# Soft mixture on hidden activations: the first mixture's second product is not formed

## The chip, the cores and the metric

One core of one Trainium2 chip. The time is in device microseconds of one execution of the whole program; lower is better. Three runs of the kernel before took 1011.64 us in the median (1011.3 to 1012.83).

## What is computed

The reference takes 4 x 8 heads of 768 steps and 48 dimensions through a gated linear attention, then 3072 rows of 384 through a mixture of four experts, then through a soft mixture of eight experts with four slots each:

```python
for t in range(S):                                   # attention
    state = f[:, :, t, :, None] * state + np.einsum('bhd,bhe->bhde', k[:, :, t], v[:, :, t])
    y[:, :, t] = np.einsum('bhd,bhde->bhe', q[:, :, t], state)
...
for e in range(4):                                   # first mixture, F = 1024
    h = np.maximum(x @ w1[e], 0.0)
    out += p[:, e:e + 1] * (h @ w2[e])
...
logits = x @ phi                                     # soft mixture, x is out; phi is 384 x 32
d = np.exp(logits - logits.max(0, keepdims=True)); d /= d.sum(0, keepdims=True) + 1e-09
slot_input = d.T @ x                                 # 32 x 384
...                                                  # per expert: relu(slot_input @ v1) @ v2
c = np.exp(logits - logits.max(1, keepdims=True)); c /= c.sum(1, keepdims=True) + 1e-09
return c @ slot_out
```

In the programs the second mixture's weights are called v1 and v2. In the profile's names, buffers that lie in one place or come from one input share a name (raw, v, w, in_moe_w_dram).

## The kernel before

All engines run by lists of steps. `first_stage` (line 48) writes one list from the text `OPENING` and a loop over 32 units of attention, and each engine goes through that list in order and does its own part of each step. A unit is two heads over half a sequence (384 steps): T turns q and k, S makes the scores, P the products k^T v, Y the outputs; C and D make the decay factors of the next quad (four heads, two units), on which VectorE scales k and q. Finished rows go over SP's queue to `x_raw`, and X splits them into a high and a low part.

The first mixture keeps fp32 precision with three fp32r products of high and low parts. `hidden` (lines 1723 to 1725) has 128 columns of w1 as the stationary operand and 384 rows of x as the moving one, so that h comes with F on partitions; ScalarE writes its high part (`relu`, line 1029), VectorE the low part (`h_low`, line 1317). `sums` (lines 1742 to 1744) then multiplies 128 rows of h by w2 (384 columns). Pieces of 9 matmuls (steps h and s) of the first expert fill attention's waits from unit 4 on; the four experts follow in loops, and `take_sums` adds each expert's share to the rows. A piece of h stands ahead of the s piece that needs the previous h, so that no engine waits.

In the last expert the new rows are turned (`turn_rows`, line 1808) and multiplied by phi (`logits`, line 1815), block by block. When the last block is done, the exponentials, the sums over rows (`early_slots_of`, line 1880), the slots' hidden layer (line 1965), its second product (line 1981) and the output (lines 2007 and 2031) follow one another. SP's queue loads v1 and v2 into places that the last expert leaves free, step by step, from line 886 on.

Of the kernel before, what the change touches and what calls it, by code (L numbers as in the profile page):

```python
# [5 lines left out]
F32 = mybir.dt.float32  # L6
# [8 lines left out]


# [4 lines left out]

OPENING = (
# [8 lines left out]
SPLITS = {6: (5, 6), 7: (7,)}  # L43
# [6 lines left out]
SHORT = (6, 7, 14, 22)  # L50


def first_stage(f_tiles):

    steps = []
    for w in OPENING.split():
        number, _, f = w[1:].partition(".")
        steps.append((w[0], int(number), int(f) if f else None))
    begun = sum(1 for step in steps if step[0] in "hs")
    pieces = []  # L60
    for k in range(HALVES - 1):
        pieces.append(("h", k, 0))
        for f in range(1, f_tiles):
            pieces.append(("h", k, f))
            pieces.append(("s", k, f - 1))
        pieces.append(("s", k, f_tiles - 1))
    for u in range(LAG, UNITS + 1):
        n = begun + 4 * (u - LAG) - sum(1 for w in SHORT if w < u)
        if u == UNITS:
            last = pieces.index(("h", HALVES - 2, f_tiles - 1))  # L70
            steps += pieces[n:last]
            steps += [(kind, HALVES - 1, None) for kind in "EFX"]
            steps += pieces[last:]
            break
        m = u // 2
        steps.append(("T", u, None))
        steps.append(pieces[n])
# [6 lines left out]
        for f in SPLITS.get(u, ()):  # L84
            steps.append(("W", f, None))
        steps.append(pieces[n + 1])
        if u % PER_HALF == 0:
            steps += [(kind, u // PER_HALF - 1, None) for kind in "EFX"]
# [7 lines left out]
        steps.append(pieces[n + 2])  # L96
        if u % PER_HALF == PER_HALF - 1:
            steps.append(("Y", u, None))
        if u not in SHORT:
            steps.append(pieces[n + 3])  # L100
        if splits:
            steps.append(("M", m + 2, None))
    steps.append(("h", HALVES - 1, 0))
# [10 lines left out]
def build(nc, q, k, v, f_logit, probs, w1, w2, phi, v1, v2, out, y_slow):  # L114
# [13 lines left out]
    QUADS = UNITS // 2  # L128
    assert B * 2 == HALVES and H == 2 * PER_HALF and QUADS == HALVES * H // QH
    STEPS = first_stage(FT)  # L130
# [24 lines left out]
    w1_hi = at("w1_hi", [P, FT, KT, P], F32R, r_w)
    w1_lo = at("w1_lo", [P, FT, KT, P], F32R, r_w + W1_PART)
    w2_hi = at("w2_hi", [P, FT, DM], F32R, r_w + 2 * W1_PART)
    w2_lo = at("w2_lo", [P, FT, DM], F32R, r_w + 2 * W1_PART + W2_PART)
    raw1 = at("raw1", [P, KT, F], F32, r_raw)
    raw2 = at("raw2", [P, FT, DM], F32, r_raw + W1_PART)  # L160
    x2 = at("x2", [P, NT * DM], F32, r_x2)
    h_hi = at("h_hi", [P, 2, BLK], F32R, r_h)
    h_lo = at("h_lo", [P, 2, BLK], F32R, r_h + 2 * BLK * 4)
    x2v = x2[:].rearrange("p (i d) -> p i d", i=NT)


    x_raw = at("x_raw", [P, KT, BLK], F32, r_x2 + (NT - BT) * DM * 4)

    o = r_x + 2 * X_PART
    raw1_0 = at("raw1_0", [P, KT, F], F32, o)
    raw2_0 = at("raw2_0", [P, FT, DM], F32, o + W1_PART)
    second = [o + W1_PART + W2_PART]
    end_of_second = r_x + (HALVES - 1) * X_HALF


    WIN = 64
    first = [r_raw]

    TS = 4
    EQ = 8
    DE = D // EQ
    SR = H * EQ
    SLOW_PART = 3 * TS * D * 4 + 2 * D * DE * 4 + 2 * TS * DE * 4

# [8 lines left out]
    kd = [small_at(first, f"kd{i}", [P, BT, QH, WIN]) for i in range(2)]  # L195
    qd = [small_at(first, f"qd{i}", [P, BT, QH, WIN]) for i in range(2)]
    v_in = [small_at(first, f"v_in{i}", [P, BT, QC]) for i in range(2)]
    v_in.append(at("v_in2", [P, BT, QC], F32, r_x2 + NT // 2 * DM * 4))
    late_slot = [r_x2 + (NT - 2 * BT) * DM * 4]
    k_in = [small_at(first, "k_in0", [P, BT, QC]), small_at(late_slot, "k_in1", [P, BT, QC])]  # L200
    q_in = [small_at(first, "q_in0", [P, BT, QC]), small_at(late_slot, "q_in1", [P, BT, QC])]
    assert late_slot[0] <= r_x2 + (NT - BT) * DM * 4
    r_logs = [first[0]]
    f_in = [small_at(first, "f_in0", [P, BT, QC])]
    total_hi = [small_at(first, "total_hi0", [P, QC], F32R)]
    assert first[0] <= r_raw + W1_PART + W2_PART

    late_x = [r_x + (HALVES - 1) * X_HALF + SLOW_PART]  # L210
    log_hi = small_at(late_x, "log_hi", [P, BT, QC], F32R)
# [3 lines left out]

    free = [r_free]

    def small(name, shape, dt=F32):
        n = 1
        for s_ in shape[1:]:  # L220
            n *= s_
# [1837 lines left out]
```

## Time and profile before

| what | value |
|---|---|
| median of three runs | 1011.64 us |
| profiled execution: span from first to last instruction | 1009.0 us |
| what lies around the span (median less span) | 2.6 us |
| TensorE busy | 992.5 us |
| VectorE, ScalarE, GpSimd busy | 356.3, 285.4, 125.0 us |
| moved by DMA | 67.06 MB |

The profiled execution's own time is its span of 1009.0 us with what lies around it, some 1011.6 us. An engine's busy time is the union of its instructions. Matmuls overlap, so a matmul's length (0.33 us) is not its price: the distance between two starts is. Where an engine waits, the profile names the instruction that let it go.

### The profile page before, as it was taken

Reading aid. Unit: us, or ns where it says so; the run is one execution under the profiler, and the core shown is the slowest. Engines: PE = TensorE matmul, PEld = TensorE weight load, DVE = VectorE, ACT = ScalarE, POOL = GpSimd, SP = SyncE. Lnnn points to the kernel's source line nnn. Section 1 sums busy time; section 2 is a strip of 40 time slices with the busy share of each in tenths; the row PEclk is TensorE's granted clock in tenths of the full one; section 3 lists DMA queues with packets and bytes.
Section 4 is the critical chain, followed back from the end, with each engine's and each line's share of the span. In section 5 each row is a group of like instructions: output and inputs, shape, how many; then the busy total and the mean of one; then the engine's idle time right before and its main releaser. Section 6 shows DMA issues by size and latency. Waiting matters only on the chain.

```text
span 1009.0 us, 18103 instructions
## 1 busy us (share of the span) xinstructions
PE 992.5 (98%) x7076; PEld 944.0 (94%) x7076; DVE 356.3 (35%) x778; ACT 285.4 (28%) x607; POOL 125.0 (12%) x147
## 2 busy tenths in 40 slices
PE   8999999999999999999999999999999999999995
PEld 6899999999999999999999999999999999999952
DVE  6665646555543222222222222222222222222433
ACT  6553443343323311111123111111231222222322
POOL 3541221122101500000014000000230000000010
PEclk9999999999999999999999999999999999999998
DMA  9763333432303110000002100000030004011595
GB/s 189 190 109 67 67 74 68 91 66 60 78 13 137 57 70 1 0 0 0 1 1 88 36 0 0 0 0 0 0 124 2 2 1 168 20 62 63 205 340 208
DMA packets 131187, 67.06 MB, mean 66 GB/s; under 512 B 106928, under 2 KB 126896, under 8 KB 131120
## 3 DMA queue, kind: packets, MB, share of 16 engines
q1 hardware_dynamic: 126480, 63.87, 22.9%
q10 hardware_dynamic: 4640, 2.31, 0.8%
q8 instruction: 41, 0.67, 0.3%
q14 instruction: 26, 0.21, 0.1%
HBM read 56.72 MB, written 4.72 MB: 61 GB/s over the span
## 4 chain that ended last, share of the span: by engine, by line
PE 94%; DVE 2%; SPq 1%; DMA 1%; ACT 1%; issue 0%; POOL 0%; DVEq 0%; ACTq 0%
PE ph L1723 14%; PE po L1742 13%; PE po L1744 13%; PE po L1743 13%; PE ph L1725 13%; PE ph L1724 13%; PE pair L1671 2%; PE pc L1699 2%; PE pc L1705 2%; PE pair L1681 1%; PE ph L1965 1%; PE po L1981 1%; PE pair L1653 1%; PE pair L1657 1%; PE pair L1808 1%; PE pc L1815 1%
## 5 line engine op out<-in xcount | busy, mean ns | idle before, releaser
L1317 DVE SCALAR_TENSOR_TENSOR h_lo<-ph,h_hi 128x384 fp32r<-128x384 f32 x256 | 142.6, 557 | 501.3 <-ACT h_hi L1029 500.1
L1029 ACT ACTIVATE h_hi<-ph 128x384 fp32r<-128x384 f32 x256 | 126.0, 492 | 508.1 <-PE ph L1725 508.0
L1723 PE MATMUL ph<-xT,w_hi 128*128 128x384 f32 (+1 forms) x768 | 263.5, 343 | 0.5 <-POOL w_lo L703 0.5
L1742 PE MATMUL po<-w_hi,h_hi 128*128 128x384 f32 x768 | 259.9, 338 | 0.1
L1725 PE MATMUL ph<-xT,w_lo 128*128 128x384 f32 (+1 forms) x768 | 257.1, 335 | 0.0
L1724 PE MATMUL ph<-xT,w_hi 128*128 128x384 f32 (+1 forms) x768 | 257.0, 335 | 0.0
L1744 PE MATMUL po<-w_hi,h_lo 128*128 128x384 f32 x768 | 257.0, 335 | 0.0
L1743 PE MATMUL po<-w_lo,h_hi 128*128 128x384 f32 x768 | 256.8, 334 | 0.0
L1723 PEld LDWEIGHTS ph<-xT,w_hi 128*128 128x128 f32 x768 | 144.2, 188 | 6.1 <-issue 5.3
L1742 PEld LDWEIGHTS po<-w_hi,h_hi 128*128 128x128 f32 x768 | 144.2, 188 | 2.3 <-issue 1.5
L1724 PEld LDWEIGHTS ph<-xT,w_hi 128*128 128x128 f32 x768 | 144.4, 188 | 0.0
L1743 PEld LDWEIGHTS po<-w_lo,h_hi 128*128 128x128 f32 x768 | 144.3, 188 | 0.0
L1744 PEld LDWEIGHTS po<-w_hi,h_lo 128*128 128x128 f32 x768 | 144.2, 188 | 0.0
L1725 PEld LDWEIGHTS ph<-xT,w_lo 128*128 128x128 f32 x768 | 144.1, 188 | 0.0
L702 POOL TENSOR_TENSOR w_lo<-raw,w_hi 128x384 fp32r<-128x384 f32 x32 | 32.9, 1028 | 447.8 <-ACT w_hi L1034 447.7
L1225 DVE TENSOR_TENSOR masked<-pair,causal 128x768 f32<-128x768 f32 x30 | 28.7, 957 | 51.7 <-PE pc L1705 40.9
L703 POOL TENSOR_TENSOR w_lo<-raw,w_hi 128x384 fp32r<-128x384 f32 x32 | 33.2, 1037 | 0.0
L1699 PE MATMUL pc<-masked,v_in 128*48 128x128 f32 x360 | 33.0, 275 | 0.0
L994 ACT ACTIVATE yT<-pc 128x384 f32<-128x384 f32 x30 | 14.7, 490 | 62.9 <-PE pc L1705 62.9
L1345 DVE SCALAR_TENSOR_TENSOR x<-po,pn,x 128x384 f32 (+1 forms) x48 | 26.7, 612 | 13.4 <-PE po L1744 13.4
L1671 PEld LDWEIGHTS pair<-qT,kT 64*128 64x128 f32 x360 | 22.4, 187 | 7.5 <-issue 6.7
L1671 PE MATMUL pair<-qT,kT 64*128 64x128 f32 x360 | 28.2, 289 | 0.2 <-DVE kT L1218 0.2
(305 smaller groups left out, 743.1 us busy)
## 6 DMA issues: line engine op xcount, KB each, us to landing
v<-in_moe_w_dram SPq DMA_DIRECT2D x12, 1536.0 KB, 9.7
raw<-in_moe_w_dram SPq DMA_DIRECT2D x6, 1536.0 KB, 8.6
q_in<-in_q_dram SPq DMA_DIRECT2D x48, 96.0 KB, 2.7
v_in<-in_v_dram SPq DMA_DIRECT2D x48, 96.0 KB, 2.6
k_in<-in_k_dram SPq DMA_DIRECT2D x47, 96.0 KB, 2.6
f_in<-in_f_logit_dram SPq DMA_DIRECT2D x43, 96.0 KB, 2.6
v<-in_moe_w_dram SPq DMA_DIRECT2D x6, 576.0 KB, 4.6
x_raw<-yT SPq DMA_DIRECT2D x46, 72.0 KB, 2.2
```

Of the source, the lines that this page charges most:

```text
L702: g.tensor_tensor(w1_lo[:, f], raw_a[:, :, c], w1_hi[:, f].bitcast(F32), ALU.subtract)
L703: g.tensor_tensor(w2_lo[:, f, :], raw_b[:, f, :], w2_hi[:, f, :].bitcast(F32), ALU.subtract).then_inc(w_lo_done, 1)
L1029: a.activation(h_hi[:, f % 2, :], ph[f % 2][:, 0:BLK], ACT.Relu).then_inc(h_hi_done, 1)
L1317: d.scalar_tensor_tensor(out=h_lo[:, f % 2, :], in0=ph[f % 2][:, 0:BLK], scalar=0.0, in1=h_hi[:, f % 2, :].bitcast(F32), op0=ALU.max, op1= ...
L1671: mm = t.matmul(banks[:, hh, cols], kT[s][rows, cols], qT_of(u)[rows, cols], start=True, stop=True)
L1699: mm = t.matmul(bank[WIN * hh:WIN * hh + D, cols], v_in[v_of(m)][:, c, head * D:(head + 1) * D], masked_of(u)[:, hh, c, :], start=True, st ...
L1723: t.matmul(bank, wh, xh, start=(kk == 0), stop=False, skip_group_check=True)
L1724: t.matmul(bank, wh, xl, start=False, stop=False, skip_group_check=True)
L1725: mm = t.matmul(bank, wl, xh, start=False, stop=(kk == KT - 1), skip_group_check=True)
L1742: t.matmul(bank, hh, w2_hi[:, f, :], start=(f == 0), stop=False, skip_group_check=True)
L1743: t.matmul(bank, hh, w2_lo[:, f, :], start=False, stop=False, skip_group_check=True)
L1744: mm = t.matmul(bank, hl, w2_hi[:, f, :], start=False, stop=(f == FT - 1), skip_group_check=True)
```

## The change

Since x = sum of p h w2 over the experts, the logits are the sum of (p h) (w2 phi), and the slot inputs are (d^T (p h)) w2. The new kernel never makes x. A chunk is 128 tokens by 512 of the 4096 hidden columns; a tile of 128 tokens has 8 chunks, and there are 24 tiles. Steps of the new list:

- t, p, v (eight chunks of w2, units 4 to 7): 12 transposes of w2, its product with phi in 12 calls, one transpose back. w2 is loaded for that, and again at the end.
- x, w, H (`hidden`): 128 tokens of x are now stationary and 512 columns of w1 move, so h comes with tokens on partitions. VectorE's `h_take` does max(h, 0) * p in one pass.
- I (`hidden_turn`): four transposes of a chunk of h; ScalarE copies them (`f_copy`).
- J (`add_logits`): four calls per chunk add its part of the logits, in pairs of chunks.
- a, b, c, d: once per tile, the logits are turned and summed over their four column groups, the running maximum is taken, the exponentials are made and turned, and d^T h is made for 8 chunks in two groups and added to `acc` on VectorE, after scaling `acc` by the change of the maximum.
- At the end: `acc` is turned, multiplied by w2, and the soft mixture goes on as before.

All of w1, split, stays in SBUF, so there is one pass over the tokens. Attention's steps are kept; after unit 31 the rest of the chunks follows.

```diff
-HALVES, UNITS, PER_HALF = 8, 32, 4
-LAG = 6
-...
-SHORT = (6, 7, 14, 22)
+FILL = {
+    6: ("t4 v2 p3", "t5 v3 p4 w0", "t6 v4 p5", "", ""),
+    7: ("t7 v5 p6 w1", "v6 p7 w2", "v7", "1", "1"),
+    8: ("2", "2", "2", "", "2"),
+    9: ("2", "2", "2", "1", "1"),
+}
+USUAL = (("1", "2", "2", "", "1"), ("1", "2", "1", "1", "1"))
...
+def chunk_steps(n):
+    steps = []
+    if n < CHUNKS - 3:
+        steps.append(("w", n + 3, None))
+    for kk in range(3):
+        steps.append(("H", n, kk))
+        if kk == 1 and n % CHUNKS == 2 and n >= 10:
+            steps.append(("a", n // CHUNKS - 1, None))
+        if kk == 0 and n % CHUNKS == 3 and n >= 11:
+            steps.append(("b", n // CHUNKS - 1, None))
+        if kk == 0 and n % CHUNKS == 4 and n >= 12:
+            steps.append(("c", n // CHUNKS - 1, None))
+        if kk == 0 and n % CHUNKS in (5, 6) and n >= 13:
+            steps.append(("d", n // CHUNKS - 1, n % CHUNKS - 5))
+    if n:
+        steps.append(("I", n - 1, None))
+    if n % 2 and n >= 3:
+        steps += [("J", n - 3, None), ("J", n - 2, None)]
...
 # SP
+            def load_w2(e):
+                sp.dma_start(w2_raw[e][:], w2_dram[e]).then_inc(w2_in[e], 16)
+            def load_w(c):
+                if 3 <= c < 3 + E:
+                    sp.wait_ge(w2T_filled, KT * PARTS * (c - 2))
...
+                if u == 2:
+                    load_w2(2)
+                if u == 3:
+                    load_w2(3)
+                    load_w(0)
+                if u == 5:
+                    load_w(3)
+                    load_w(4)
...
+            sp.wait_ge(h_filled, begin + 1)
+            load_w2n(E - 1)
+            for e in range(E2 - 1):
+                sp.wait_ge(h_filled, begin + e + 2)
+                load_v1(e)
+            sp.wait_ge(acc_filled, 2 * TILES)
+            load_v1(E2 - 1)
+            load_v2(0)
+            sp.wait_ge(pe_c, PE_AT["slots", 0])
+            for e in range(1, 5):
+                load_v2(e)
+            for e in range(5, E2):
+                sp.wait_ge(pe_c, PE_AT["first", e - 5])
+                load_v2(e)
...
 # VectorE
+            def h_take(n):
+                i, c = divmod(n, CHUNKS)
+                dve.wait_ge(h_filled, n + 1)
+                ...
+                d.tensor_scalar(h_tok[n % RING][:], h_bank[n % 3][:], 0.0, pn[:, i, e:e + 1], ALU.max,
+                                ALU.mult).then_inc(h_taken, 1)
...
 # TensorE
-            def sums(e, b, half, f, s):
-                ...
+            def hidden(n, kk):
+                ...
+                    at_least(pe, f_taken, n - 2)
+                t.matmul(bank, xh, w_hi[c][:, kk, :], start=(kk == 0), stop=False)
+                t.matmul(bank, xl, w_hi[c][:, kk, :], start=False, stop=False)
+                mm = t.matmul(bank, xh, w_lo[c][:, kk, :], start=False, stop=(kk == KT - 1))
+            def hidden_turn(n):
+                pe.wait_ge(h_taken, n + 1)
+                for j in range(FJ):
+                    mm = t.transpose(h_bank[n % 3][:, j * P:(j + 1) * P], h_tok[n % RING][:, j * P:(j + 1) * P], ident[:])
+            def add_logits(n):
+                pe.wait_ge(f_taken, n + 1)
+                for j in range(FJ):
+                    mm = t.matmul(l_bank[SLOTS * j:SLOTS * (j + 1), 0:P], w2phi[:, c, SLOTS * j:SLOTS * (j + 1)],
+                                  fT[n % F_RING][:, j, :], start=(c == 0), stop=(c == CHUNKS - 1))
+            def slots_add(i, g):
+                pe.wait_ge(d_done, i + 1)
+                at_least(pe, acc_done, 2 * i + g)
+                for j in range(4):
+                    n = CHUNKS * i + 4 * g + j
+                    mm = t.matmul(c_bank[SLOTS * j:SLOTS * (j + 1), :], d_tok[i % 2][:], h_tok[n % RING][:], start=True, stop=True)
```

TensorE in the first mixture, outside attention. Before, at the end of a block of the last expert (w1_hi, w2_hi and their low parts are the split weights, xT the rows, po the sums):

```order
L1742 MATMUL po<-w2_hi_52,h_hi_57 128x384
L1743 MATMUL po<-w2_lo_53,h_hi_57 128x384
L1744 MATMUL po<-w2_hi_52,h_lo_58 128x384
L1834 MATMUL pair<-ident_78,logitT_119 128x96
L1723 MATMUL ph<-xT_49,w1_hi_50 128x384
L1724 MATMUL ph<-xT_49,w1_hi_50 128x384
L1725 MATMUL ph<-xT_49,w1_lo_51 128x384
```

and now, at the end of chunk 5 and the beginning of chunk 6 of a tile (L1692 is `hidden_turn`, L1704 `add_logits`, L1725 `slots_add`):

```order
L1684 MATMUL po<-w_hi_54,x_lo_94 128x512
L1685 MATMUL po<-w_lo_62,x_hi_90 128x512
L1692 MATMUL ph<-ident,h_tok_76 128x128 x4
L1704 MATMUL po<-fT_88,w2phi 32x128 x4
L1704 MATMUL po<-fT_86,w2phi 32x128 x4
L1683 MATMUL ph<-w_hi_55,x_hi_90 128x512
L1684 MATMUL ph<-w_hi_55,x_lo_94 128x512
L1685 MATMUL ph<-w_lo_63,x_hi_90 128x512
L1725 MATMUL po<-h_tok_81,d_tok_123 32x512
L1725 MATMUL po<-h_tok_82,d_tok_123 32x512
L1725 MATMUL po<-h_tok_83,d_tok_123 32x512
L1725 MATMUL po<-h_tok_84,d_tok_123 32x512
```

The second product's matmuls are gone; between the products of the hidden layer stand transposes and products on 32 columns of the array.

SP's queue at the start, before (raw_0 are pieces of the first expert's weights, k_in_70 and q_in_72 quads 1 and 3): first from the load of quad 2's k to unit 0's rows, then at unit 3 (L740 with quad 3's k, L766 with its q).

```order
L740 DMA k_in_69<-in_k_dram 128x4x48 x3
L734 DMA raw_0_60<-in_moe_w_dram 128x3x256
L735 DMA raw_0_61<-in_moe_w_dram 128x2x384
L745 DMA x_raw<-yT_98 48x384 x2
L766 DMA q_in_71<-in_q_dram 128x4x48 x3
L772 DMA v_in_68<-in_v_dram 128x4x48 x3
```

```order
L740 DMA k_in_70<-in_k_dram 128x4x48 x3
L734 DMA raw_0_60<-in_moe_w_dram 128x3x256
L735 DMA raw_0_61<-in_moe_w_dram 128x2x384
L766 DMA q_in_72<-in_q_dram 128x4x48 x3
L728 DMA f_in_73<-in_f_logit_dram 128x4x48 x3
```

Now at the same places (w_raw of 128x8x384 is an expert's w2, of 128x3x512 a chunk of w1; units 0 to 2, then unit 3):

```order
L745 DMA k_in_146<-in_k_dram 128x4x48 x3
L783 DMA w_raw_98<-in_moe_w_dram 128x8x384
L751 DMA x_raw<-yT_161 48x384 x2
L771 DMA q_in_147<-in_q_dram 128x4x48 x3
L778 DMA v_in_180<-in_v_dram 128x4x48 x3
L870 TENSOR_LOAD slow_flag
L870 ISA x2
L783 DMA w_raw_99<-in_moe_w_dram 128x8x384
```

```order
L783 DMA w_raw_101<-in_moe_w_dram 128x8x384
L791 DMA w_raw_65<-in_moe_w_dram 128x3x512
L745 DMA k_in_181<-in_k_dram 128x4x48 x3
L771 DMA q_in_182<-in_q_dram 128x4x48 x3
L738 DMA f_in_148<-in_f_logit_dram 128x4x48 x3
```

Whole experts of w2 now stand among and ahead of attention's inputs; a third one is loaded between the two pieces shown.

SP's queue at the end of the new program (w_2 and w_3 are w2 of the third and the fourth expert, v_n of 128x3x1024 is v1 of expert n, of 128x8x384 its v2), two pieces; between them stand the v1 loads of experts 1 to 5, alike:

```order
L914 DMA w_2_185<-in_moe_w_dram 128x8x384
L914 DMA w_3_186<-in_moe_w_dram 128x8x384
L917 DMA v_0_187<-in_moe_w_dram 128x3x1024
L917 DMA v_1_188<-in_moe_w_dram 128x3x1024
L917 DMA v_2_189<-in_moe_w_dram 128x3x1024
```

```order
L917 DMA v_6_193<-in_moe_w_dram 128x3x1024
L917 DMA v_7_194<-in_moe_w_dram 128x3x1024
L920 DMA v_0_195<-in_moe_w_dram 128x8x384
L920 DMA v_1_196<-in_moe_w_dram 128x8x384
L920 DMA v_2_197<-in_moe_w_dram 128x8x384
```

The load of w_3 waits for the first chunk of the last tile, and five more v2 loads close the row. Before, v1 was loaded during the whole last expert, and three of the v2 during its last block.

## Rows read from the trace of the kernel before

**Rows 1.** The page's head, its part 1 for TensorE, and the granted clock in 40 slices.
```profile
span 1009.0 us, 18103 instructions
PE 992.5 (98%) x7076; PEld 944.0 (94%) x7076; DVE 356.3 (35%) x778; ACT 285.4 (28%) x607; POOL 125.0 (12%) x147
...
PEclk9999999999999999999999999999999999999998
```

**Rows 2.** Busy time by stage (us): each engine with instructions, granted clock, DMA share, GB/s.
```profile
0.00:65.60 65.60, 61.38 (x570) 51.90 (x570) 40.93 (x102) 37.26 (x83) 30.16 (x44) 1.00 0.79 169
65.60:297.20 231.60, 231.53 (x2038) 216.18 (x2037) 129.84 (x319) 88.20 (x199) 44.34 (x54) 1.00 0.34 69
...
20.00:25.00 5.00, 5.00 (x88) 4.09 (x86) 4.20 (x14) 4.05 (x9) 4.13 (x5) 1.00 0.77 173
25.00:30.00 5.00, 4.88 (x30) 3.87 (x26) 2.30 (x4) 2.08 (x6) 3.92 (x5) 1.00 0.38 100
30.00:35.00 5.00, 4.46 (x39) 3.79 (x39) 3.51 (x8) 3.42 (x9) 0.00 (x0) 1.00 0.64 144
35.00:40.00 5.00, 5.00 (x47) 4.42 (x45) 3.75 (x9) 3.04 (x7) 1.81 (x2) 1.00 1.01 246
...
400.00:500.00 100.00, 100.00 (x578) 99.96 (x577) 24.40 (x45) 15.76 (x32) 0.00 (x0) 1.00 0.00 0
...
955.00:985.00 30.00, 29.59 (x388) 16.84 (x390) 11.56 (x36) 6.76 (x16) 2.78 (x2) 1.00 0.99 347
...
970.00:975.00 5.00, 5.00 (x94) 2.87 (x87) 0.92 (x5) 0.47 (x1) 0.00 (x0) 1.00 1.06 374
```

**Rows 3.** TensorE in order of time around unit 7's turn: start, length (us), line, count.
```profile
53.72 0.25 PE L1637 MATMUL pc<-log_hi,causal_r 128*128 128x192 f32 x1
53.81 0.28 PE L1638 MATMUL pc<-log_lo,causal_r 128*128 128x192 f32 x1
...
55.33 0.34 PE L1744 MATMUL po<-w_hi,h_lo 128*128 128x384 f32 x1
55.51 0.49 PE L1653 MATMUL pair<-ident,qd 128*128 128x128 f32 x3
55.83 0.49 PE L1657 MATMUL pair<-ident,kd 128*128 128x128 f32 x3
...
56.69 0.33 PE L1723 MATMUL ph<-xT,w_hi 128*128 128x384 f32 x1
```

**Rows 4.** TensorE in order of time around the logits of a block in the last expert.
```profile
788.52 0.34 PE L1744 MATMUL po<-w_hi,h_lo 128*128 128x384 f32 x1
788.79 0.86 PE L1815 MATMUL pc<-x2T,phi_sb 128*32 128x128 f32 x18
...
790.22 0.34 PE L1723 MATMUL ph<-xT,w_hi 128*128 128x384 f32 x1
```

**Rows 5.** The chain that ended last, after the last mixture matmul: start, length (us).
```profile
958.33 0.18 PE po L1744
...
966.93 0.85 PE pair L1942 x6
...
968.20 6.66 PE ph L1965 x120
...
981.35 9.21 PE po L1981 x112
```

**Rows 6.** Groups by line and shape: count, busy us, mean ns, idle before.
```profile
L1207 DVE TENSOR_TENSOR qd<-qd,q_in 128x384 f32<-128x384 f32 x16 | 10.6, 664 | 0.7 <-DMA q_in<-in_q_dram 0.6
L1548 DVE TENSOR_TENSOR cR_lo<-po,cR_hi 128x512 fp32r<-128x512 f32 x1 | 0.7, 681 | 0.0
...
L1029 ACT ACTIVATE h_hi<-ph 128x384 fp32r<-128x384 f32 x256 | 126.0, 492 | 508.1 <-PE ph L1725 508.0
```

**Rows 7.** SP's queue in order of time, and the page's part 6 for q.
```profile
33.00 1.57 SPq L766 DMA_DIRECT2D q_in<-in_q_dram  x3
...
q_in<-in_q_dram SPq DMA_DIRECT2D x48, 96.0 KB, 2.7
```

More of the change, by code:

```diff
@@ L14 @@
 P = 128
+P = 128
 SAFE_EXP = 2.3e17
@@ new lines, in first_stage, with split_x, chunks, fill @@
+def first_stage():
+    total = TILES * CHUNKS
+    steps = []
+    halves = [1]
+    split = [0]
+    begun = [0]
+    def split_x(tile_done):
+        while split[0] < TILES and split[0] // 3 < halves[0] and split[0] < tile_done + X_RING:
+            steps.append(("x", split[0], None))
+            split[0] += 1
+    def chunks(count):
+        for n in range(begun[0], min(begun[0] + count, total)):
+            steps.extend(chunk_steps(n))
+            if n % CHUNKS == CHUNKS - 1:
+                split_x(n // CHUNKS + 1)
+        begun[0] = min(begun[0] + count, total)
+    def fill(what):
+        for w in what.split():
+            if w.isdigit():
+                chunks(int(w))
+            else:
+                steps.append(token(w))
+    for w in OPENING.split():
+        if w == "X0":
+            split_x(0)
+        else:
+            steps.append(token(w))
+    for u in range(LAG, UNITS):
@@ L75, in first_stage @@
         m = u // 2
+        p = FILL.get(u, USUAL[u % 2])
         steps.append(("T", u, None))
-        steps.append(pieces[n])
+        fill(p[0])
         if u % 2 and m + 2 < UNITS // 2:
@@ L193, in small_at @@
         return at(name, shape, dt, a)
[L195 to L201, printed above, removed]
@@ L393, in build @@
         y_final = sem("y_final")
-        y_redone = [sem(f"y_redone{k}") for k in range(HALVES)]
         sp_past = sem("sp_past")
@@ L1751, in _, with combine @@
+            def combine(part):
+                if part == 1:
+                    pe.wait_ge(c_exp, 1)
+                    pe.wait_ge(y_taken, UNITS)
+                    turn_combine(0)
+                if part == 2:
+                    pe.wait_ge(c_copied, 1)
+                    for i in range(DIRECT):
+                        mm = t.transpose(bST[:, i * P:(i + 1) * P], c_rep[:, i].rearrange("p r s -> p (r s)"), ident[:])
+                    mm.then_inc(r_turned, 1)
             pe.wait_ge(zeroed, 1)
@@ L1959, in first_product @@
+            assert step(mm) == PE_AT["slots", 0]
+            pe.wait_ge(fold_made, 2)
+            pe.wait_ge(act_c, A_SLOTS)
+            for kk in range(KT):
+                mm = t.matmul(po[2][:, kk * SLOTS:(kk + 1) * SLOTS], slot_sb[:, kk * P:(kk + 1) * P],
+                              fold[:, 0:SLOTS], start=True, stop=True)
+            assert step(mm) == PE_AT["slotsT", 0]
             def first_product(x):
```

1354 lines of the change are left out of this document (561 added, 793 removed), and 2 rows, old and new, of the table OPENING.

## The prediction

> **What bounds the kernel now.** I read the page's head first, then busy time by stage, then single stretches of the order of time on TensorE, and last the chain of waits at the end. The head says that TensorE is busy for 992.5 of 1009.0 us at full granted clock [rows 1]. The stages say where: the reader should see 100.00 of 100 us busy between 400 and 500 us, with 578 matmuls in it, so one 384-column matmul of the first mixture every 0.173 us, and VectorE and ScalarE at a quarter and less [rows 2]. So there the length of TensorE's instruction stream is the time. 4608 such matmuls take 4608 x 0.173 = 797 us, half of them (399 us) the second product. Two ends are bound otherwise: before unit 8 (first transpose at 65.6 us) the DMA engines are busy for 0.79 of the time, and from 35 to 40 us wholly [rows 2]; after the last mixture matmul (starting at about 958.2) a chain of dependent steps runs to 1009.0, 50.8 us in all [rows 5].
>
> The profiled span is 1009.0 us and the runs' median 1011.64; I make the sum on the span and add the 2.6 us around it. A difference under 0.2% (2 us) counts as none.
>
> **Prices, from rows.** 192-column matmuls start 0.09 us apart where 384-column ones start 0.173 apart [rows 2, 3]: the stream costs 0.45 ns per column. A 512-column one then takes 0.173 + 128 x 0.00045 = 0.231 us. Bounds: 0.222 (a fixed part of 0.02 in the 0.173) to 0.24.
> Six transposes between mixture matmuls: from the start of the matmul before (55.33) to the fourth after them (56.69) are 1.36 us, less 4 x 0.173 leaves 0.67, so 0.11 each [rows 3].
> fp32 products on 32 columns of the array leave two records a call, and the sets of different column groups run side by side: 120 records, 30 sets of four, take 6.66 us with 256 columns (0.22 a set), 28 sets with 384 columns 9.21 us (0.33) [rows 5]. By that slope a set of 128 costs 0.11, of 512 0.43.
> Going into and out of such products costs more: 18 records (six sets of 128, 0.66) between mixture matmuls lengthen the stream from 788.52 to 790.22 by 1.70 - 4 x 0.173 = 1.01 us, so 0.34 us for the change of shape in and out [rows 4].
>
> **The loop.** It runs 24 tiles of 8 chunks, 192 in all.
> - Hidden layer: 1728 matmuls of 512 columns replace 2304 of 384: 1728 x 0.231 = 398.5 against 398.6. Nothing is won here. The Trainium skill, TensorE: Matmul & The Clock Gate, section Back-to-back issue gap, gives columns / 2.4 + 2.5 ns; that makes 216 ns of 512 columns and a sum 26 us lower. For 384 it makes 162.5 ns where the trace has 173, so I keep the row.
> - Second product: gone, -399 us. Gone with it the turned rows and logits of the last expert: 72 transposes (7.9) and 8 logit groups of 1.0, some 16 us ahead of the end.
> - Turning h: 768 transposes x 0.11 = 84.5.
> - Logits by w2 @ phi: 96 pairs of chunks, four sets and one change of shape: 96 x (0.44 + 0.34) = 75.3.
> - Slot inputs: 48 groups of two 512-column sets, each with a change of shape: 48 x (0.86 + 0.34) = 58.
> - Turning logits and exponentials: four fp32 records near the six of 0.85 us in the tail [rows 5], 0.6, and one transpose: 24 x 0.72 = 17.3. Bounds 0.5 to 1.1 each.
> Together 633.6 us, 3.30 per chunk, or 26.4 per tile.
> VectorE and ScalarE get a 512-column pass per chunk each. The nearest rows are 0.68 us (128x512 out of PSUM on VectorE) and 0.49 (384 columns, ScalarE) [rows 6]; with sums and small steps about 1.1 and 0.7 of 3.30 us. A chunk's transposes stand behind the next chunk's nine matmuls, which cover 2.1 us plus the previous transposes' 0.44; the pass with its 0.33 us of matmul latency needs 1.1. So I cost it nothing; without that cover it is 1.1 us per chunk.
>
> **The start.** Before unit 8 the new order adds eight w2 chunks, 12 transposes (1.32), six sets with a change of shape (1.0) and one transpose (0.12) each, 19.5 us, and two chunks (4.6 until unit 8); it drops 12 pieces of 9 matmuls (18.7). The loads weigh more. On SP's queue four w2 loads of 1.57 MB and one w1 chunk of 0.79 now stand ahead of q(3), where two pairs of 0.79 stood: 5.5 MB more, 14.7 us at the 374 GB/s that weights moved at between 970 and 975 us, with the engines full (347 over 955 to 985). From 20 to 35 us the engines had 0.23, 0.62 and 0.36 of 5 us free, 6 us; so q(3), which landed at about 38 (issued from 33.00 on, 2.7 to land), lands 8.7 later, near 47 [rows 2, 7]. VectorE's four scalings of quad 3 wait for it (at most 0.66 each [rows 6]) and stand ahead of its copy for the first w2 chunk, so TensorE goes on at 50. Then come seven more turns of w2, the eight products and eight transposes back (18.1), 2.8 units of attention (11.2) and the 4.6: 33.9 us. k(4) and q(4) are now loaded behind two w1 chunks after unit 5's rows have gone out, about 10.5 us later with six issues, while TensorE has 6 us of work until it needs a copy queued behind them on VectorE: 6.5 with the scalings. Unit 8 starts at 90.4, 24.8 later than before. Bounds: 71 (all loads hidden) and 98.
>
> **Attention from unit 8 on** keeps its instructions: 231.6 us for 23 units less 810 matmuls make 3.98 us each [rows 2], 24 of them 95.5. From here k and q of the next quad have two chunks (6.6 us) of cover where they need some 8.7; VectorE then waits a us or two, which TensorE's next chunk hides.
>
> **The end.** After the last hidden matmul the last tile's turn, logits, exponential and sums run bare, then accT, w2 and the turn of the slots: about 17.8 us of links like those of the tail now (ScalarE and VectorE passes of 0.5 to 0.7, latencies of 0.35). From the first v1 product on the code is the old one: 22.4 us to the last second product and 18.4 after it [rows 5]. But the weights come late: from chunk 185 on, 17 loads of 1.57 MB stand on SP's queue, of which most were home before. 17 x 4.2 us = 71.2, begun 22 us before the last hidden matmul ends, are through 49.2 after it; then the last second product (1.3) and 18.4: 69, against 50.8 now. Bounds: 58.6 (no load late) to 75 (347 GB/s).
>
> **Sum.** 90.4 + 95.5 + (633.6 less 4.6 before unit 8 and 4.4 in the end = 624.6) + 0.8 for seven transposes of the combine weights + 69 = 880.3; with 2.6 around it **883 us**. Against now: +24.8 at the start, -172 in the middle, +18 at the end.
>
> **The rivals.**
> - The loads at the start are hidden. For it: 6 us free just before, SP far ahead. Against: 0.79 busy and three full stretches. Unit 8 at 71: 864 us. Chance 0.12.
> - A change of shape costs twice 0.34. For it: the only such rows go from full-width fp32r products to 32 columns and back, here transposes stand directly before. Against: six sets in 0.86 us leave little room. 152 changes in the loop and start x 0.34 = 52: 935 us. Chance 0.17.
> - **Slower than now**: the pass on VectorE isn't hidden, because attention's masks and scalings stand ahead of it in VectorE's queue or PSUM banks come free late, and TensorE waits at every chunk's transposes. It decides from (1009.0 - 880.3) / 192 = 0.67 us per chunk on; a bare pass costs 1.1, so 883 + 211 = 1094. For it: three engines hand each chunk round, and each must be on time, where ScalarE had 508 us to spare between its passes [rows 6]. Against: 2.5 us of cover for 1.1. Chance 0.04.
> - The clock falls from 2.4 to 1.2 GHz in the loop, because transposes and narrow products take the place of dense ones: 720 us would become 1440, and a fifth of that loss already cancels the gain; all of it 1600 us. Against: 1.00 granted from 65.6 to 297.2 us, with attention's transposes and narrow products in it [rows 2], and only at the very end less [rows 1]. Chance 0.01. The Trainium skill, TensorE: Matmul & The Clock Gate, section Part 4: PE-mode transpose, says that transposes do not count as activity; by it this rival would come in the w2 stage first; no row of this profile shows it.
> That the second product stays after all can be left out: none of its matmuls is in the new order.
>
> **How the numbers follow.** Forecast 0.66, the others 0.12, 0.17, 0.04, 0.01. Faster: 0.66 + 0.12 + 0.17 = 0.95; slower 0.05; within 0.2% nothing. The range reaches from the first rival with half of what a matmul of 0.222 us would save (15.6; 855) to the second (936). The forecast's own range, from the bounds of matmul, start and end, is 862 to 905.
>
> **What would show it.** Hidden matmuls 0.231 us apart; a tile every 26.4 us after attention; unit 8's transposes at 90; waits of TensorE near 45 to 50 us and before w2 chunk 7; DMA full from the last tile to some 49 us after it, with TensorE waiting for v2 loads in the second products. Wrong it is if TensorE shows a wait at each chunk, if the granted clock leaves 1.00 in the loop, or if the stretch without attention runs at other than 3.3 us per chunk.

## The result, and the profile after

The changed kernel takes **895.3 us** (median of 4 runs, 892.63 to 896.79) against 1011.47 us beside it (1010.73 to 1012.83): 0.885 of the time before, 95% interval 0.8832 to 0.8869. The prediction was 883 (855 to 936). The profiled execution spans 893.6 us; 1.7 us lie around it.

The page's head, TensorE's busy time and the granted clock, as [rows 1]:

```profile
span 893.6 us, 17304 instructions
...
PE 832.3 (93%) x7079; PEld 613.8 (69%) x7079; DVE 370.8 (41%) x793; ACT 261.5 (29%) x539; POOL 88.1 (10%) x91
...
PEclk9788899999999999999999999999999999999798
```

TensorE is still the bound, but no longer everywhere: before it was idle for 16 us of its span, now for 61. The idle time lies at the two ends, where the DMA engines are mostly busy (0.85 of the time and more, but 0.32 and 0.57 from 60 us to unit 8) and the clock dips. Busy time by stage (columns as in [rows 2]):

```profile
20.00:40.00 20.00, 13.41 (x126) 11.23 (x126) 6.65 (x20) 7.08 (x16) 4.01 (x5) 0.79 0.95 262
40.00:60.00 20.00, 10.96 (x121) 9.44 (x122) 8.46 (x21) 7.22 (x16) 0.00 (x0) 0.70 0.94 270
60.00:80.00 20.00, 16.23 (x245) 13.81 (x243) 9.01 (x25) 11.96 (x25) 7.18 (x6) 1.00 0.32 107
80.00:107.40 27.40, 16.75 (x158) 13.81 (x159) 12.14 (x19) 10.94 (x18) 12.71 (x6) 0.75 0.57 162
...
681.00:818.60 137.60, 137.60 (x998) 99.39 (x987) 49.81 (x92) 31.33 (x63) 0.00 (x0) 1.00 0.25 92
818.60:893.60 75.00, 47.59 (x541) 23.32 (x539) 14.92 (x35) 11.93 (x25) 2.77 (x2) 0.85 0.85 309
```

From 107.4 us (unit 8) to 818.6 (the last hidden matmul) TensorE waits once, for 0.2 us, and the clock stays whole; all of the change's parts per chunk lie there. In order of time on TensorE, the middle of the last full tile:

```profile
804.25 0.39 PE L1684 MATMUL ph<-w_hi,x_lo 128*128 128x512 f32 x1
804.48 0.39 PE L1685 MATMUL ph<-w_lo,x_hi 128*128 128x512 f32 x1
804.71 0.60 PE L1692 MATMUL ph<-ident,h_tok 128*128 128x128 f32 x4
805.24 0.64 PE L1704 MATMUL po<-fT,w2phi 128*32 128x128 f32 x16
805.81 0.50 PE L1683 MATMUL po<-w_hi,x_hi 128*128 128x512 f32 x1
806.15 0.39 PE L1684 MATMUL po<-w_hi,x_lo 128*128 128x512 f32 x1
...
809.00 0.40 PE L1685 MATMUL ph<-w_lo,x_hi 128*128 128x512 f32 x1
809.33 1.07 PE L1725 MATMUL po<-h_tok,d_tok 128*32 128x512 f32 x8
810.32 0.50 PE L1683 MATMUL ph<-w_hi,x_hi 128*128 128x512 f32 x1
```

Hidden matmuls start 0.23 us apart. Four transposes (L1692) and a pair's logits (L1704) put 806.15 - 804.48 - 2 x 0.23 = 1.21 us between two of them; four transposes alone cost 0.44 at the chunks without logits, so the pair costs 0.77. The slot group (L1725) puts 810.32 - 809.00 - 0.23 = 1.09 us between two of them, and the matmul after the next comes 0.1 later than usual, as behind the logits (806.15 - 805.81 = 0.34): 1.2 us in all.

The waits of TensorE, summed (waited for, by whom, total us, times, longest):

```profile
PE ph L1650 <- DVE w2T L1318: 14.0, 3, 10.2
PE pair L1599 <- DVE kT L1212: 11.5, 2, 11.3
PE po L1854 <- DMA v<-in_moe_w_dram: 9.4, 4, 2.7
PE pair L1599 <- ACT kT L1002: 3.0, 1, 3.0
...
PE pair L1732 <- ACT logit L1136: 1.7, 1, 1.7
...
PE po L1704 <- ACT fT L1052: 0.3, 1, 0.3
```

None of them is in the loop: the 0.3 us for ScalarE's turned h is a single wait, after the last hidden matmul. The loop's one wait of 0.2 us is for VectorE's `acc`. Against the sum of the prediction: unit 8 at 107.4 instead of 90.4 (+17.0); from there to the last hidden matmul 711.2 instead of 720.9 (-9.7); the end 75.0 instead of 69 (+6.0). So each end has a cost that the sum didn't have, and the loop is a little cheaper. The runs below ask for the cause of each.

### The profile page after: what moved, and what is told of

Same layout as the page of the kernel before. It is cut to its first block, busy times and chain, and to the rows that moved or that the text cites. A ratio compares the mean times of both kernels' runs of the same rounds, so it can differ in the third digit from the quotient of the medians.

```text
span 893.6 us, 17304 instructions
## 1 busy us (share of the span) xinstructions
PE 832.3 (93%) x7079; PEld 613.8 (69%) x7079; DVE 370.8 (41%) x793; ACT 261.5 (29%) x539; POOL 88.1 (10%) x91
## 4 chain that ended last, share of the span: by engine, by line
PE 85%; SPq 6%; DMA 3%; DVE 2%; issue 1%; ACT 1%; DVEq 0%; ACTq 0%
PE ph L1683 12%; PE ph L1685 10%; PE ph L1684 10%; PE ph L1692 6%; PE po L1704 6%; PE po L1683 6%; PE po L1725 5%; PE po L1685 5%; PE po L1684 5%; PE po L1692 3%; PE pair L1599 3%; PE pc L1627 2%; DMA v<-in_moe_w_dram 2%; PE pc L1633 2%; SPq L745 2%; PE pair L1581 1%
## 5 line engine op out<-in xcount | busy, mean ns | idle before, releaser
L1052 ACT ACTIVATE fT<-ph 128x512 f32<-128x512 f32 x128 | 76.5, 597 | 326.4 <-PE ph L1692 326.4
L1683 PE MATMUL ph<-w_hi,x_hi 128*128 128x512 f32 x384 | 168.2, 438 | 0.0
L1685 PE MATMUL ph<-w_lo,x_hi 128*128 128x512 f32 x384 | 151.4, 394 | 0.0
L1684 PE MATMUL ph<-w_hi,x_lo 128*128 128x512 f32 x384 | 150.9, 393 | 0.0
L1332 DVE TENSOR_SCALAR h_tok<-ph,pn 128x512 f32<-128x512 f32 x128 | 96.0, 750 | 87.0 <-PE ph L1685 86.2
L1683 PEld LDWEIGHTS ph<-w_hi,x_hi 128*128 128x128 f32 x384 | 72.4, 189 | 47.1 <-issue 36.9
L1683 PE MATMUL po<-w_hi,x_hi 128*128 128x512 f32 x192 | 84.4, 440 | 0.0
L1684 PEld LDWEIGHTS ph<-w_hi,x_lo 128*128 128x128 f32 x384 | 72.9, 190 | 8.6
L1692 PE MATMUL ph<-ident,h_tok 128*128 128x128 f32 x512 | 76.6, 272 | 0.0
L1685 PE MATMUL po<-w_lo,x_hi 128*128 128x512 f32 x192 | 75.7, 394 | 0.0
L1684 PE MATMUL po<-w_hi,x_lo 128*128 128x512 f32 x192 | 75.2, 392 | 0.0
L1692 PEld LDWEIGHTS ph<-ident,h_tok 128*128 128x128 f32 x512 | 63.6, 140 | 16.7
L1704 PE MATMUL po<-fT,w2phi 128*32 128x128 f32 x1536 | 62.1, 279 | 0.3 <-ACT fT L1052 0.3
L1725 PE MATMUL po<-h_tok,d_tok 128*32 128x512 f32 x384 | 52.9, 623 | 1.4 <-DVE acc L1362 1.2
L1704 PEld LDWEIGHTS po<-fT,w2phi 128*32 128x32 f32 x1536 | 36.1, 109 | 16.7 <-issue 16.1
L1599 PE MATMUL pair<-qT,kT 64*128 64x128 f32 x360 | 29.7, 300 | 14.5 <-DVE kT L1212 11.5
```

The source lines that it names most:

```text
L1052: a.activation(fT[n % F_RING][:].rearrange("p j t -> p (j t)"), h_bank[n % 3][:], ACT.Copy).then_inc(f_taken, 1)
L1332: d.tensor_scalar(h_tok[n % RING][:], h_bank[n % 3][:], 0.0, pn[:, i, e:e + 1], ALU.max, ALU.mult).then_inc(h_taken, 1)
L1599: mm = t.matmul(banks[:, hh, cols], kT[s][rows, cols], qT_of(u)[rows, cols], start=True, stop=True)
L1683: t.matmul(bank, xh, w_hi[c][:, kk, :], start=(kk == 0), stop=False)
L1684: t.matmul(bank, xl, w_hi[c][:, kk, :], start=False, stop=False)
L1685: mm = t.matmul(bank, xh, w_lo[c][:, kk, :], start=False, stop=(kk == KT - 1))
```

## The experiments

Each is an edit of the changed kernel, whose own time is 895.3 us. Single executions differ at the two ends: among the eight profiles whose start is the changed kernel's, unit 8 begins between 104.4 and 110.6 us, and unchanged ends took 74.2 to 77.9 us. So a few us of a total decide nothing; the verdicts rest on stretches and rows.

### A bare VectorE pass (the slower rival's price)

```
-    if n:
-        steps.append(("I", n - 1, None))
+    steps.append(("I", n, None))
```

> Each chunk's transposes stand directly behind its own nine matmuls instead of behind the next chunk's, so TensorE has nothing to do while VectorE passes h. Theory (the pass is hidden in the changed kernel by order alone, and bare it costs the 1.1 us that the slower rival of the prediction is priced at): 192 x 1.1 = 211 us more, 1095 to 1115 us, slower than the kernel before; TensorE waits for h once per chunk. Rival A (part of it is covered, by the queue of TensorE or because VectorE reads the bank early): under 0.67 us a chunk, under 1020. Rival B (a gap in every chunk lowers the granted clock as the waits at the start did, 0.70 to 0.79 there): 1150 us or more with a granted clock under 0.9 in the loop.

Measured: **1103.2 us**, 207.9 more, slower than the kernel before. The waits:

```profile
PE ph L1691 <- DVE h_tok L1331: 116.2, 128, 1.6
PE po L1691 <- DVE h_tok L1331: 54.0, 64, 0.8
```

192 waits, one per chunk, 170.2 us together; the stretch from unit 8 to the last hidden matmul is 208.8 us longer, 1.09 per chunk. Theory holds, both rivals fall: the granted clock stays at 1.00 in this loop too, with a gap of 0.8 to 0.9 us in every chunk. So the changed kernel wins only because its order puts nine matmuls of the next chunk in front of the transposes.

### One w2 load instead of four (the bytes at the start)

```
-                sp.dma_start(w2_raw[e][:], w2_dram[e]).then_inc(w2_in[e], 16)
+                if e == 0:
+                    sp.dma_start(w2_raw[3][:], w2_dram[e]).then_inc(w2_in[e], 16)
...
-                        mm = t.transpose(... w2_raw[e][...] ...)
+                        mm = t.transpose(... w2_raw[3][...] ...)
```

> Only one of the four w2 matrices is loaded at the start and every turn reads it, so the combined phi matrices of three experts are those of the first: 4.72 MB fewer on SP's queue before the loads of quad 3, and TensorE's instructions as they were. Theory (the start is late because k, q of quad 3 and unit 3's rows wait behind w2): 4.72 MB at 374 GB/s are 12.6 us; q(3) lands near 41 instead of 53.3 us, unit 8 begins at 92 to 97 instead of 107.4, the wait of some 10 us before the last w2 chunk stays (k(4), q(4) still stand behind two w1 chunks), and the time is 880 to 886 us. Rival (TensorE's longer stream and the hand-over of w2 between three engines set the start, and the loads are only beside it): unit 8 at 104 or later, 891 us or more.

Measured: **886.7 us**, 8.6 less, with unit 8 at 98.4. The wait before unit 4's scores shrinks from 11.3 to 3.7 us; the one before the last w2 chunk stays (10.0). The loads do delay the start; by less than the expectation said (unit 8 at 92 to 97), although q(3) lands at 42.3 us, near the 41 expected.

### The same loads in another order

```
+                if u == 1:
+                    next_kq(3)
                 if u == 3:
+                    next_gates(4)
+                    load_v(3)
+                    load_w2(2)
                     load_w2(3)
                     load_w(0)
                 if u == 4:
+                    next_gates(5)
+                    next_kq(4)
                     load_w(1)
```

(`load_v(4)` goes to u == 5, ahead of the w1 chunks, and the old places of these loads are skipped.)

> The same instructions and bytes; on SP's queue k, q of quad 3 go right behind unit 1's rows, the gates and v of the next quad ahead of w2(2), w2(3) and the first w1 chunk, and the gates, k and q of quad 4 ahead of w1 chunks 1 and 2. Theory (it is the place in the queue, not the bytes): the waits before unit 4's scores (11.3 us) and before the last w2 chunk (10.2) go and a few us at the first w2 turns with them; unit 8 begins at 84 to 92 us instead of 107.4 and the time is 873 to 881 us. Rival (the bytes as a whole are late, so another load is missed instead, w2(2), w2(3) or the w1 chunks): unit 8 at 102 or later, 889 us or more.

Measured: **885.5 us** (880.4 to 887.8; 0.874 of the kernel before, 0.8712 to 0.8767), unit 8 at 98.4, between the two accounts. The wait of 10.2 before the last w2 chunk falls to 2.7, so that one was k(4) and q(4) behind two w1 chunks, and the place in the queue alone cures it. But unit 4's scores still wait 11.0 us, although q(3) lands at 42.4 us instead of 53.3. The waits, and VectorE in order of time before the copy that is waited for:

```profile
PE pair L1601 <- DVE kT L1214: 11.2, 2, 11.0
...
PE ph L1652 <- DVE w2T L1320: 5.0, 3, 2.7
```

```profile
44.13 1.50 DVE L1295 TENSOR_TENSOR x_lo<-x_raw,x_hi 128x384 fp32r<-128x384 f32 x3 [9.79 <-ACT x_hi L1035]
45.66 0.56 DVE L1214 COPY kT<-pair 128x384 f32<-128x384 f32 x1
```

The copy of unit 4's k stands on VectorE behind the low halves of x, these wait for ScalarE's high halves, and those for unit 3's rows, which are read back into x_raw over the same queue as the weights (they landed at 43.5 us). The first attempt at the theory had the wrong load: it isn't q(3) that stops TensorE first but the rows.

### That order, and x and quad 3's scalings later

```
-    "... B3.0 B3.1 X0 T4 A3.0 S4 P4 A3.1 Z3.0 Z3.1 t0 Y4 T5 t1 p0 G4 S5 ..."
+    "... B3.0 B3.1 T4 A3.0 S4 P4 A3.1 t0 Y4 X0 T5 t1 Z3.0 Z3.1 p0 G4 S5 ..."
```

(k and q of quad 3 go further up as well, ahead of w2(1).)

> The other order of the loads, with k, q of quad 3 now ahead of w2(1), and the order of work at the start changed with it: the halves of x of the first half (which need unit 3's rows) are made after unit 4's scores and the first w2 turn, and quad 3's scalings after the second w2 turn, so that no copy for TensorE stands behind them on VectorE. Theory (with the loads alone, unit 4's scores still waited 11.0 us, now for the rows of unit 3 through VectorE's queue): unit 4's scores at 37 to 40 instead of 46 to 47 us, unit 8 at 84 to 92, 871 to 880 us. Rival (the wait only moves to the next instruction that needs w2 or the rows): unit 8 at 96 or later, 883 us or more.

Measured: **882.3 us**, 13.0 less; unit 4's scores at 36.9, unit 8 at 92.75, a little over the range of the theory and under the rival's. The longest of the remaining waits of TensorE:

```profile
PE ph L1651 <- DVE w2T L1319: 7.2, 2, 4.5
```

The wait of 11 us is gone (0.8 us in two waits is left); 4.5 us are back later, before the fourth w2 chunk, because VectorE's copy for the third now stands behind a mask, the states and the shares of the experts. Order alone, with every byte and instruction of the changed kernel, brings back 14.6 of the 17.0 us that the start cost more than predicted, between these two profiles (11.7 to 17.8 against the eight named above).

### Logits chunk by chunk, and by fours

Chunk by chunk:

```
-    if n % 2 and n >= 3:
-        steps += [("J", n - 3, None), ("J", n - 2, None)]
+    if n >= 2:
+        steps.append(("J", n - 2, None))
```

> Logit products chunk by chunk instead of for two chunks together: the same 768 products, in 191 groups instead of 96. Theory (every change of the array's shape into 32-column products and back costs about 0.33 us): 95 x 0.33 = 31 us more, 926 us, and a group of one chunk lengthens the stream by 0.55 us. Rival (the 0.77 us of a pair are the price of its instructions, 0.385 a chunk however they are grouped): 895 us, within 3.

Measured: **929.0 us**, 33.7 more: 27.6 between unit 8 and the last hidden matmul, 3.2 by a later unit 8 and 2.9 in the end, both within what single executions differ by. TensorE in order of time:

```profile
834.66 0.39 PE L1685 MATMUL ph<-w_lo,x_hi 128*128 128x512 f32 x1
834.89 0.60 PE L1692 MATMUL ph<-ident,h_tok 128*128 128x128 f32 x4
835.42 0.43 PE L1704 MATMUL po<-fT,w2phi 128*32 128x128 f32 x8
835.77 0.50 PE L1683 MATMUL po<-w_hi,x_hi 128*128 128x512 f32 x1
836.11 0.40 PE L1684 MATMUL po<-w_hi,x_lo 128*128 128x512 f32 x1
```

836.11 - 834.66 - 2 x 0.23 - 0.44 = 0.55 us for one chunk's logits, as expected. Two singles less one pair are 2 x 0.55 - 0.77 = 0.33 us: the price of going into such products and out once, which this document calls a change of the array's shape. Whether the shape makes it, the step from fp32r to fp32 products or the first load of narrow weights, no run separates. (95 x 0.33 would be 31; directly before attention's scores or outputs a chunk's logits cost 0.35 instead of 0.55.)

By fours:

```
-    if n % 2 and n >= 3:
-        steps += [("J", n - 3, None), ("J", n - 2, None)]
+    if n % 4 == 1 and n >= 5:
+        steps += [("J", n - b, None) for b in (5, 4, 3, 2)]
...
-RING, F_RING, X_RING = 13, 3, 4
+RING, F_RING, X_RING = 13, 4, 4
```

(l_sb and dT share ones_f's place, and three small tiles share others', to make room for the fourth fT.)

> Logit products of four chunks together (a ring of four turned h instead of three; the room comes from small tiles that now share memory): 48 changes of shape fewer. The single groups cost 33.7 / 95 = 0.355 us per change. Theory: 48 x 0.35 = 17 us less, 878 us (875 to 882). Rival (ScalarE's copy of the fourth turned h now waits for the products that free its place, and TensorE waits for it in turn): 885 or more, with waits of TensorE for turned h.

Measured: **887.1 us**, 8.2 less, at the rival's number but not for its reason: the waits show none for turned h. TensorE in order of time around one group of four:

```profile
787.42 0.39 PE L1691 MATMUL po<-w_lo,x_hi 128*128 128x512 f32 x1
...
788.18 1.08 PE L1710 MATMUL po<-fT,w2phi 128*32 128x128 f32 x32
...
789.53 0.39 PE L1690 MATMUL ph<-w_hi,x_lo 128*128 128x512 f32 x1
```

789.53 - 787.42 - 2 x 0.23 - 0.44 for the transposes between are 1.21 us for four chunks: with 0.55 for one and 0.77 for two that makes 0.22 a chunk and 0.33 a group. A tile without attention takes 25.5 instead of 26.2 us, two changes of shape fewer, and from unit 8 to the last hidden matmul 12.1 us are gone. That is less than the theory's 17: its 0.35 a change came from a total of which 6.1 us lay at the two ends, and directly before attention's outputs a pair had cost only 0.58 instead of 0.77. But unit 8 begins 1.4 us later, and the end takes 77.4 us instead of 75.0. The chain of waits there, after the last v2 load (start, length, count):

```profile
861.97 2.82 PE po L1860 x16
...
867.00 1.28 PE ph L1879 x4
868.28 1.53 PE po L1879 x6
```

and the same steps in the changed kernel:

```profile
873.30 1.53 PE po L1854 x16
...
876.44 0.71 PE ph L1873 x4
877.14 1.05 PE po L1873 x6
```

The same instructions take up to 1.84 times as long. The granted clock is 0.50 from 859 to 869 us in this run, the lower of its two levels (1.2 and 2.4 GHz), after the waits for v2; in the changed kernel it is 1.00 from 838 to 884 us, through the same waits. In all these steps take 8.65 instead of 5.70 us, and those 3 us are no part of the edit.

### Slot products beside the logits

```
-        if kk == 0 and n % CHUNKS in (5, 6) and n >= 13:
-            steps.append(("d", n // CHUNKS - 1, n % CHUNKS - 5))
...
+    if n % CHUNKS in (5, 7) and n >= 13:
+        steps.append(("d", n // CHUNKS - 1, n % CHUNKS // 2 - 2))
```

> The two groups of slot products of a tile are issued directly behind a logit pair (at the ends of chunks 5 and 7) instead of inside chunks 5 and 6: the same instructions, 48 changes of shape fewer, less the few that were neighbours already. Theory: 48 x 0.33 = 16 us less, 877 to 882 us; the tile without attention takes 25.5 instead of 26.2 us. Rival (the slot products have other operands than the logit products, and going from one to the other costs as much as coming from full width): 895 us, within 3. A third outcome: the ring of 13 h tiles is freed later and TensorE waits for h, which would show as waits of the transposes on VectorE's h and a time above 895.

Measured: **878.5 us** (876.9 to 881.1; 0.8686 of the kernel before, 0.8664 to 0.8708), 16.8 less, 25.5 us per tile without attention. So the slot products behind the logits, with other operands, don't pay again. Both edits together, with each slot group behind a logit group of four:

> The four-chunk logit groups, and each slot group directly behind one of them (ends of chunks 5 and 1): two changes of shape per tile instead of six, 96 fewer. Theory: 96 x 0.35 = 34 us less, 861 us (857 to 866), 24.8 us per tile without attention. Rival (the h tiles are freed exactly when they are needed again, and the turn of the logits waits for VectorE's sum): 870 or more, with waits of TensorE for h or for the accumulator in every tile.

Measured: **865.6 us**, 29.7 less, at the upper edge of the expected range; 24.8 us per tile without attention, no waits for h or the sums inside the loop.

### The end without late weights

```
-            for e in range(1, 5):
-                load_v2(e)
...
-                pe.wait_ge(v2_in[x], 16)
+                pe.wait_ge(v2_in[0], 16)
```

(the loads of v2 5 to 7 go as well)

> Seven of the eight v2 loads are left out and every second product reads the first, so the output's second expert layer is that of one expert: no weight is late at the end. Theory (18 us of the end's growth are two things: links that are 6 us longer than I took them, and 9.4 us of waits for v2): the tail from the last hidden matmul shrinks by 9 to 10 us to 65 to 66, the time is 885 to 887. Rival (the prediction's account: links of 58.6 us in all, the rest is late weights): tail 59 to 60, 879 to 880 us.

Measured: **885.2 us**, 10.1 less; the end takes 64.7 us. So late weights cost 10.3 of the 75.0 (9.5 to 13.2 against the unchanged ends named above), and the links are 6.1 longer than the 58.6 of the prediction. Its chain of waits shows where:

```profile
824.81 1.98 PE po L1719 x8
...
832.05 1.71 PE ph L1794 x8
833.76 7.09 PE po L1807 x64
```

The two slot groups take 1.98 (above) and 1.97 us where the loop has 0.99 for the same eight records; eight transposes 1.71, against 0.88 at full clock; 64 records with w2 7.09, where [rows 5] give 64 / 112 x 9.21 = 5.3. The granted clock is 0.71 from 818.8 to 830 us in this run and 0.64 from 830 to 840, that is a mean between the two levels of 1.2 and 2.4 GHz; the bare steps of the last tile before it leave TensorE waiting at every link. Twice 0.98, 0.8 and 1.8 us make 4.6 of the 6.1.

### Loads of the end released earlier

```
-            sp.wait_ge(pe_c, PE_AT["slots", 0])
             for e in range(1, 5):
+                sp.wait_ge(pe_c, PE_AT["half" if e < 3 else "slots", 0])
                 load_v2(e)
```

(`half` is counted after the first half of the w2 products, and the last seven combine transposes move to between the halves.)

> Against the changed kernel only the end: v2(1) and v2(2) are loaded once the first half of the products with w2 is over instead of all, and the last seven transposes of the combine weights go between the two halves. Theory (the queue of loads ran dry at 840.0 us, and the next load took 7.3 us after that instead of 4.3): 3 us less, 891 to 893 us, the last v2 home some 3 us earlier. Rival (the links, not the loads, set the end): the waits for v2 shrink by 3 us and TensorE's end stays, 895 us.

Measured: **890.5 us** (887.5 to 891.0; 0.8811 of the kernel before, 0.8798 to 0.8825), about 5 less. The end takes 69.9 instead of 75.0 us, and the last v2 is home 50.8 us after the last hidden matmul instead of 54.6: 3.8 for the loads, where 3 were expected; the other 1.3 lie behind the last products, in the output, which the edit doesn't touch. The w2 products are now two groups of 32 records, the wait of 1.7 us for the exponential in front of them is gone, and they run faster, at a granted clock of 1.00 from 828 us on, where the changed kernel had 0.64 from 830 to 840:

```profile
828.41 2.79 PE po L1810 x32
...
831.57 2.76 PE po L1810 x32
```

5.55 us instead of 7.1. How much this shorter chain by itself gave wasn't separated: v2(1) to v2(4) waited for its end in the changed kernel, and that end came 18.9 instead of 22.1 us after the last hidden matmul, so it alone would have released them some 3 us sooner (an estimate from these two).

### Everything together

> Everything together: logit products by four chunks with the slot products beside them, the order of the start, the earlier loads of the end. Theory (the parts lie in different stretches and add up, though the end is bound by its loads, so that what the last seven chunks save comes back there): 865.6 less 16 to 20 for the start and 3 for the end, 844 us (840 to 850), 0.835 of the kernel before. Rival (the parts share a bound, the DMA engines, so that less than half of the start's gain shows): 855 or more.

Measured: **847.6 us** (845.7 to 852.0), **0.8388** of the kernel before (0.8366 to 0.841). Its page:

```profile
span 848.0 us, 17326 instructions
...
PE 806.9 (95%) x7079; PEld 625.9 (74%) x7079; DVE 366.5 (43%) x793; ACT 260.2 (31%) x539; POOL 88.1 (10%) x91
...
```

47.7 us less than the change alone. In the profiled executions it is 45.6: 14.8 by unit 8 (92.55), 30.8 between it and the last hidden matmul (680.4 instead of 711.2), and nothing in the end, which takes 75.0 again. The last v2 is home 52.9 us after the last hidden matmul, 1.7 sooner than in the changed kernel, less than the 3.8 of the run before (probably because the faster loop covers less of the loads; not shown); and the steps after it ran at the low clock in this execution (2.82 us for the last 16 records, as above) and took 3.0 longer, of which the output behind them gave 1.3 back.

## Why the prediction came out as it did

**The loop: right, by its own terms.** The hidden matmul of 512 columns takes 0.230 us where 0.231 was taken from the slope of [rows 2, 3]. The Trainium skill, TensorE: Matmul & The Clock Gate, section Back-to-back issue gap, gives 216 ns by its formula for a single matmul and some 131 ns for a sustained stream; the trace agrees with neither, and the 26 us that hung on the first didn't come. Turning h costs 0.44 a chunk as predicted, the logits 0.77 a pair (0.78), the slot group 1.20 (1.20). A tile without attention takes 26.2 to 26.6 us (26.4). The 9.7 us that the stretch is shorter than the sum are mostly two small terms: turning the logits and exponentials took 0.45 + 0.12 instead of 0.72 (24 times, 3.7 us), and an attention unit some 3.85 instead of 3.98 (24 times, 3.1).

**The change of shape: right.** The 0.34 us read from one insertion [rows 4] is 0.33 here, shown by groups of one, two and four chunks (0.55, 0.77, 1.21 us). The rival that it costs twice that (935 us) is excluded; so is that of hidden loads at the start (unit 8 at 71).

**The pass of VectorE: right, and shown.** It cost nothing where it was hidden, and 1.09 us a chunk where it was bare, against 1.1 in the rival; that rival's 1094 us was 1103, on a base that was itself 12 higher.

**The clock in the loop: right.** 1.00 throughout, with transposes and narrow products in it. By the Trainium skill, TensorE: Matmul & The Clock Gate, section Part 4: PE-mode transpose, a transpose doesn't count as busy in the way other matmuls do; the prediction said that by it the w2 stage would show a fall first. The granted clock fell at the start and at the end, but after waits: from 60 to 80 us, with four w2 chunks of twelve transposes each, it was 1.00. Other matmuls stand between those transposes, so no run here decides on the page's statement.

**The start: the failed step is "so TensorE goes on at 50", with the 33.9 and the 6.5 us behind it.** In SP's queue:

```profile
37.22 3.58 SPq L791 DMA_DIRECT2D w_raw<-in_moe_w_dram  x1
40.91 6.15 SPq L745 DMA_DIRECT2D k_in<-in_k_dram  x3
47.10 3.98 SPq L771 DMA_DIRECT2D q_in<-in_q_dram  x3
```

Three issues of q take 3.98 us instead of 1.57 [rows 7], those of k 6.15, behind the w2 loads and a w1 chunk, and q(3) lands at 53.3, not 47. TensorE came to its second w2 chunk at 56.2 (+6.2). Ahead of that the trace had a wait of 11.3 us that the prediction did not name at all, for rows read back behind w2, through VectorE's queue. It overlaps with the wait for q(3): with q(3) early and the rows late (the first of the two orders) TensorE came to its second w2 chunk at 53.7, with both early (the second) at 42.3. Most of the 9.0 us by which the first order brought unit 8 forward are the shorter wait before the last w2 chunk. The wait for k(4) and q(4) was foreseen in its place and taken at 6.5; it was 10.2, with nine small loads behind two w1 chunks. What remains of the 17, some 7 us, are two waits of 2.0 and 2.2 us for the copies in between and work at the lower clock after the long ones. TensorE in order of time:

```profile
67.20 1.04 PE L1650 MATMUL ph<-ident,w_raw 128*128 128x128 f32 x8
68.08 0.60 PE L1650 MATMUL po<-ident,w_raw 128*128 128x128 f32 x4
...
88.49 1.94 PE L1650 MATMUL ph<-ident,w_raw 128*128 128x128 f32 x8 [10.23 <-DVE w2T L1318]
90.22 1.06 PE L1650 MATMUL po<-ident,w_raw 128*128 128x128 f32 x4
```

Eight transposes take 0.88 us from start to start in mid-stream, and 1.73 after the wait of 10.23.

**The end: the mechanism was right, one term too small.** The 17 loads are what ends last: TensorE waits 9.4 us for v2, and without those loads the end is 10.3 shorter. The step that was mis-sized is "about 17.8 us of links": from the last hidden matmul to the first v1 product they take 24.0 us. Most of the difference (4.6 of 6.2 us) is the clock, which the prediction took as full. It reaches the end through the loads, which the prediction took to follow each other without a pause: they were through 54.6 us after the last hidden matmul, not 49.2. v2(1) may be loaded only when the products with w2, one of these links, are over; the queue was empty by then (at 840.05 us), and the next load landed 7.3 us later.

So the sum is 12 us low: +17 and +6 at the ends, less 9.7 in the loop, with 0.9 less around the span. That it came so near is partly luck: the two ends were taken 23 us too short, and the loop, 9.7 too long, hid part of that.

## What to carry to other kernels

Price the body by instruction stream, and price the ends anew: when a change adds loads, list everything that shares the queue with them, small transfers that come back from memory included, and follow on each engine what stands behind the instruction that waits for them. Put narrow products next to each other; here each change of shape that was avoided gave about 0.33 us, and 96 of them 30 us. A stage bound by loads may give nothing back for a shorter stream beside it (the end took 75.0 us with the shorter loop as well), and after its waits there TensorE ran, in some executions, the next work at up to twice its price.

## What was not expected of the hardware

- A gap of 0.8 to 0.9 us in every chunk left the granted clock at 1.00 for 920 us. In the changed kernel it fell to 0.70 and 0.75 in stretches of the start with waits of 10 to 11 us, and to 0.71 and then 0.64 between 818.6 and 840 us, where the steps of the end run bare, with waits of 0.3 to 1.7 us between them.
- In the end the same steps ran at either level in the profiles of kernels that share them: the last 16 records of the second product took 1.53 or 2.82 us, and with 2.82 the steps behind them took up to 1.8 times as long in some profiles and no longer in others.
- Behind transfers of 1.57 MB the issues themselves took longer: k and q of quad 3 took 10.1 us to issue, six issues, where the three of q took 1.57 before. (Before, the three of the next quad took 2.94.)
